# First two rounds of a fused attention and MLP kernel: a half transposed on TensorE, an own buffer for the first x, and a new order on GpSimd

**Trace summary.** One profiled execution on the slowest core, in us unless ns is written; L12 is line 12 of the kernel. 1 busy time (PEld: TensorE's weight loads), 2 busy tenths in 40 slices (PEclk: granted clock), 3 DMA queues, 4 the chain that ended last, 5 costly groups with the idle time before them and its releaser, 6 DMA issues.

```text
span 1174.4 us, 33911 instructions
## 1 busy us (share of the span) xinstructions
PE 1152.8 (98%) x13488; PEld 1065.1 (91%) x13488; DVE 785.7 (67%) x1422; ACT 665.6 (57%) x1273; POOL 788.0 (67%) x533
## 2 busy tenths in 40 slices
PE   7998999999999999999999999999999999999998
PEld 5888999999999999999999999999999999999997
DVE  6776666776666767666766666767666666666664
ACT  3455565555555556565555555556555555555554
POOL 5798857877577785757877577775757877577000
PEclk9899999999999999999999999999999999999999
DMA  6313031310313112031220313112031220311100
GB/s 188 81 37 86 18 97 40 82 53 23 71 40 95 40 40 76 18 95 40 77 58 21 74 40 95 40 40 73 22 95 40 70 65 18 69 40 40 42 15 15
DMA packets 59369, 66.76 MB, mean 57 GB/s; under 512 B 8655, under 2 KB 52431, under 8 KB 57419
## 3 DMA queue, kind: packets, MB, share of 16 engines
q1 hardware_dynamic: 59339, 66.34, 21.5%
HBM read 41.53 MB, written 24.77 MB: 56 GB/s over the span
## 4 chain that ended last, share of the span: by engine, by line
PE 91%; POOL 6%; DMA 1%; DVE 1%; SPq 1%; issue 0%; ACT 0%; DVEq 0%; POOLq 0%; ACTq 0%
PE sums L696 32%; PE work L664 20%; PE work L675 20%; PE sums L699 15%; POOL pool_acc L222 2%; POOL pool_prod L220 2%; PE work L674 2%; PE work L663 2%; DMA turned_dram<-stage 1%; DVE stage L592 1%; DMA x_in<-x_dram 1%; POOL pool_acc L225 0%; POOL pool_acc L213 0%; DMA stage<-turned_dram 0%; POOL pool_prod L214 0%; POOL xt_b L375 0%
## 5 line engine op out<-in xcount | busy, mean ns | idle before, releaser
L696 PE MATMUL sums<-w_out,g_hi 64*128 64x384 f32 x4096 | 624.1, 353 | 3.4 <-DVE g_lo L518 2.9
L513 DVE SCALAR_TENSOR_TENSOR work<-relu,work 128x512 f32<-128x512 f32 x512 | 331.2, 693 | 324.9 <-ACT relu L420 322.7
L699 PE MATMUL sums<-w_out,g_lo 64*128 64x192 f32 x4096 | 534.8, 248 | 0.4 <-issue 0.4
L420 ACT ACTIVATE relu<-work 128x512 f32<-128x512 f32 x512 | 279.5, 601 | 333.7 <-PE work L675 333.1
L696 PEld LDWEIGHTS sums<-w_out,g_hi 64*128 64x128 f32 x4096 | 407.1, 185 | 24.5 <-DVE g_lo L518 2.7
L699 PEld LDWEIGHTS sums<-w_out,g_lo 64*128 64x128 f32 x4096 | 412.8, 188 | 0.0
L425 ACT CAST g_hi<-work 128x512 fp32r<-128x512 f32 x512 | 300.7, 587 | 78.3 <-DVE work L513 75.7
L518 DVE TENSOR_TENSOR g_lo<-work,g_hi 128x512 fp32r<-128x512 f32 x512 | 330.1, 686 | 14.1
L222 POOL TENSOR_TENSOR pool_acc<-pool_acc,pool_prod 128x768 f32<-128x768 f32 x155 | 289.6, 1869 | 0.0
L220 POOL TENSOR_TENSOR pool_prod<-x_in,w_soft 128x768 f32<-128x768 f32 x155 | 242.0, 1561 | 0.1
L663 PE MATMUL work<-xt_a,w_in 64*128 64x512 f32 x762 | 227.3, 404 | 6.9 <-DVE w_in L568 3.7
(11 more groups left out here) (54 smaller groups left out, 998.1 us busy)
## 6 DMA issues: line engine op xcount, KB each, us to landing
x_in<-x_dram SPq DMA_DIRECT2D x60, 336.0 KB, 5.3
turned_dram<-stage SPq DMA_DIRECT2D x31, 384.0 KB, 2.3
out_dram<-out_stage SPq DMA_DIRECT2D x120, 96.0 KB, 1.8
stage<-turned_dram SPq DMA_DIRECT2D x124, 64.0 KB, 1.9
stage<-turned_dram SPq DMA_DIRECT2D x124, 32.0 KB, 1.8
w_raw<-weight_gen_dram SPq DMA_DIRECT2D x60, 56.0 KB, 5.2
w_out_raw<-moe_w_out_dram SPq DMA_DIRECT2D x1, 1152.0 KB, 15.1
x_in<-x_dram SPq DMA_DIRECT2D x2, 384.0 KB, 6.4
```

The lines of the kernel that those rows point to most:

```text
L420: nc.scalar.activation(t.relu[:, m % 2, :], t.work[m % BANKS][:], ACT.Relu, bias=3.0).then_inc(s.relu_ready, 1)
L513: nc.vector.scalar_tensor_tensor(bank[:], t.relu[:, m % 2, :], 6.0, bank[:], ALU.min, ALU.mult).then_inc(s.gated, 1)
L696: nc.tensor.matmul(t.sums[n][:, 0:2 * D], t.g_hi[rows, m % G_SLOTS, n * P:(n + 1) * P], t.w_out[rows, j, :], start=(j == 0 and part == 0), ...
L699: ins = nc.tensor.matmul(t.sums[n][:, D:2 * D], t.g_lo[rows, m % G_SLOTS, n * P:(n + 1) * P], t.w_out[rows, j, 0:D], start=False, stop=las ...
```

**Starting point.**

| | before |
|---|---|
| time, median of 3 | 1174.83 us (1174.79 to 1175.46) |
| profiled execution, its own time | 1176.19 us |
| span of the profile | 1174.4 us |
| TensorE busy | 1152.8 us (98%) |
| VectorE, ScalarE, GpSimd busy | 785.7, 665.6, 788.0 us |
| TensorE between 120 and 375 us | busy for 255.0 of 255 us, granted clock 1.00 |
| ScalarE's wait for the moved second half of round 0 (L429) | 6.6 us |

**Task.**

```python
# x (4, 4096, 192), weight_gen (4, 4096, 8, 7), w_in (192, 2048), w_out (2048, 192), all float32
w = np.exp(weight_gen - np.max(weight_gen, axis=-1, keepdims=True))
w = w / (np.sum(w, axis=-1, keepdims=True) + 1e-09)
x_pad = np.concatenate([np.zeros((B, K - 1, D)), x], axis=1)
x_unf = x_pad[:, idx, :].reshape(B, S, K, H, D // H)      # idx: the K tokens up to each token
y = np.einsum('bshk,bskhg->bshg', w, x_unf).reshape(B * S, D)
h = y @ w_in
out = (h * np.clip(h + 3.0, 0.0, 6.0) / 6.0) @ w_out
```

**Modification.** The second half of round 0 is no longer turned by VectorE and moved through DRAM. TensorE transposes it from pool_acc into the work banks 0 and 1 in two parts at duo 6; ScalarE and VectorE split it from there, as they do with the first half. From duo 6 on every tile uses the bank two further on, and duos 6 and 7 have another order of products. The x of round 0 has a buffer of its own, x_first, whose space serves as out_stage later, so the next x is loaded at once. GpSimd's softmax shift of round 1 stands ahead of the last tap of its first attention, the low parts of round 1's first half ahead of the last tap of the next half's attention, and those of round 1's second half inside round 2's first attention. The maximum, exp and sum of round 1's softmax come one duo earlier, those of exp and sum of round 2 one and two duos later, and the last splits of w_in and w_out are reordered. The stores of round 0 are one transfer each.

The diff, cut to its core. Left out are the new counts of the moves through DRAM, the arguments q and x that go through to bank_of and x_tap, the renamed x_first and x0_loaded at the first loads, and views of tiles.

```diff
@@ -63,15 +63,34 @@
 HI_AT = (12, 5)
-SECOND_MAX_AT, SECOND_EXP_AT, SECOND_SUM_AT, SECOND_TURN_AT = 2, 3, 4, 3
-FIRST_EXP_AT, FIRST_SUM_AT, FIRST_HI_AT = 15, 15, 13
-FIRST_TURN_AT = ({10: range(0, 6)}, TURN_AT[1])
-SPLIT_TAP = 3
+SECOND_MAX_AT, SECOND_EXP_AT, SECOND_SUM_AT = 1, 2, 3
+FIRST_EXP_AT, FIRST_SUM_AT, FIRST_HI_AT = 16, 17, 13
+FIRST_TURN_AT = ({10: range(0, 6)}, {16: range(0, 6)})
+SPLIT_TAP = 6
+
+
+TRANSPOSE_DUO = 6
+TRANSPOSE_PARTS = 2
 def slot(m):
     return (m // TILES) % 2, m % TILES
+
+
+def in_first_round(q):
+
+    return isinstance(q, int) and q == 0
+
+
+def bank_of(q, m):
+
+    return (m if in_first_round(q) and m < 2 * TRANSPOSE_DUO else m + 2) % BANKS
+
+
+def parts_after_transposes(d, second_fill):
+
+    return {(6, 0): [(10, 0)], (6, 1): [(10, 1), (11, 0)], (7, 0): [(11, 1)], (7, 1): [(12, 0)]}[d, second_fill]
...
@@ -86,7 +105,8 @@
 def turns_before(q, d, second_fill):
     ended = (d > HALF_DUOS + 1) + (d > DUOS + 1)
-    return 1 + 2 * (DUOS - 1) * q + 2 * (d - FIRST_DUO) + second_fill - ended
+    transposes = 0 if in_first_round(q) and d < TRANSPOSE_DUO else TRANSPOSE_PARTS
+    return 1 + 2 * (DUOS - 1) * q + 2 * (d - FIRST_DUO) + second_fill - ended + transposes
...
...
     def load_next_x(q):
-        sp.wait_ge(s.attn_ready, attended(q, 1))
+        if not in_first_round(q):
+            sp.wait_ge(s.attn_ready, attended(q, 1))
...
-    def store_first():
-        sp.wait_ge(s.out_staged, GT)
-        sp.dma_start(in_dram(dram.out, D, 0, GT * D), t.out_stage[:, 0, :]).then_inc(s.stored[0], 16)
-
-    def store_second():
-        sp.wait_ge(s.out_staged, 2 * GT)
-        for n in range(GT):
-            for a in range(QUADS):
-                start = (GT + n + a * TOKENS * FB // B) * D
-                sp.dma_start(bass.AP(dram.out.tensor, start, [[TOKENS * D, FB // B], [S * D, B], [1, D]]),
-                             t.out_stage[n * FB:(n + 1) * FB, 1, a * D:(a + 1) * D]).then_inc(s.stored[1], 16)
+    def store_first(half):
+        sp.wait_ge(s.out_staged, GT * (half + 1))
+        sp.dma_start(in_dram(dram.out, D, half * GT * D, GT * D), t.out_stage[:, half, :]).then_inc(s.stored[half], 16)
...
-    sp.sem_inc(s.stored[0], 16 * (GT - 1))
-    sp.wait_ge(s.tap_ready, K)
+    for half in range(2):
+        sp.sem_inc(s.stored[half], 16 * (GT - 1))
     load_next_weights(0)
     load_next_x(0)
-    move(0, 1)
     load_next_weights(1)
+    store_first(0)
     move(1, 0)
-    store_first()
     load_next_x(1)
     load_next_weights(2)
     move(1, 1)
-    store_second()
+    store_first(1)
...
@@ -377,15 +393,18 @@
         pool.wait_ge(s.xt_lo_ready, inputs_split(q, half))
     def attend_half(q, half, before_tap=None):
-        attend(nc.gpsimd, t, t.pool_prod, t.pool_acc, half, s.pool_step,
+        attend(nc.gpsimd, t, t.x_in, t.pool_prod, t.pool_acc, half, s.pool_step,
                ATTN_STEPS * (2 * q + half - 1), s.attn_ready, before_tap)
-    def round_ahead(q, last=False):
+    def round_ahead(q, third=False, last=False):
         pool.wait_ge(s.w_soft_ready, q + 1)
         pool.wait_ge(s.x_loaded, x_loads(q))
         pool.wait_ge(s.block_turned, blocks_turned(q - 1, 0))
-        attend_half(q, 0)
-        x_lo(q - 1, 1)
+        if third:
+            attend_half(q, 0, before_tap=lambda: x_lo(q - 1, 1))
+        else:
+            attend_half(q, 0)
+            x_lo(q - 1, 1)
         pool.wait_ge(s.block_turned, blocks_turned(q - 1, 1))
         attend_half(q, 1)
...
@@ -394,17 +413,22 @@
         if not last:
             softmax_scale(q + 1)
-    softmax_shift(1)
+    pool.wait_ge(s.w_soft_ready, 1)
+    pool.wait_ge(s.x0_loaded, 16 * X0_DMAS)
+    pool.wait_ge(s.x0_rest_loaded, 16)
+    pool.wait_ge(s.tap_ready, K)
+    attend(nc.gpsimd, t, t.x_first, t.pool_prod, t.pool_acc, 1, s.pool_step, 0, s.attn_ready,
+           before_tap=lambda: softmax_shift(1))
     softmax_scale(1)
     pool.wait_ge(s.w_soft_ready, 2)
     pool.wait_ge(s.x_loaded, x_loads(1))
-    attend_half(1, 0, before_tap=lambda: x_lo(0, 1))
-    pool.wait_ge(s.block_turned, blocks_turned(0, 1))
-    attend_half(1, 1)
+    attend_half(1, 0)
+    pool.wait_ge(s.transposed, TRANSPOSE_PARTS)
+    attend_half(1, 1, before_tap=lambda: x_lo(1, 0))
     softmax_shift(2)
-    x_lo(1, 0)
     softmax_scale(2)
-    with pool.Fori(2, PAIRS - 1) as q:
+    round_ahead(2, third=True)
+    with pool.Fori(3, PAIRS - 1) as q:
         round_ahead(q)
     round_ahead(PAIRS - 1, last=True)
...
                              bias=3.0).then_inc(s.relu_ready, 1)
...
-        act.wait_ge(s.moved[half], halves_moved(q, half))
+        act.wait_ge(s.moved[half], halves_moved(q))
         nc.scalar.copy(t.xt_a[:, half, 0, :], moved_a(t, half)).then_inc(s.xt_hi_ready, 1)
         for odd in range(2):
             nc.scalar.copy(block_b(t, half, odd, odd), moved_b(t, half, odd)).then_inc(s.xt_hi_ready, 1)
+    def x_hi_first(half, bank_pair, bank_b):
+        if half == 1:
+            act.wait_ge(s.transposed, TRANSPOSE_PARTS)
+        nc.scalar.copy(by_rows_a(t.xt_a[:, half, 0, :]), banks_a(bank_pair)).then_inc(s.xt_hi_ready, 1)
+        for odd in range(2):
+            nc.scalar.copy(by_rows_b(block_b(t, half, odd, odd)), bank_b(t, odd)).then_inc(s.xt_hi_ready, 1)
+
     def evacuate(q, half, first):
         if not first:
-            act.wait_ge(s.stored[half], stores(q, half))
+            act.wait_ge(s.stored[half], stores(q))
+        elif half == 0:
+            act.wait_ge(s.tap_ready, K)
+            act.wait_ge(s.attn_ready, attended(0, 1))
         for n in range(GT):
             if n % 2 == 0:
...
@@ -447,11 +481,13 @@
             evacuate(q, 1, first)
         if skipped(2 * d, last):
             return
+        if first and d == TRANSPOSE_DUO:
+            x_hi_first(1, turned_pair(t), turned_b)
         relu(q, 2 * d)
         relu(q, 2 * d + 1)
         g_hi(q, 2 * d)
         g_hi(q, 2 * d + 1)
-        if d == HI_AT[1]:
+        if d == HI_AT[1] and not first:
             x_hi(q, 1)
         if d == (FIRST_HI_AT if first else HI_AT[0]) and not last:
             x_hi(q + 1, 0)
@@ -468,21 +504,17 @@
         act.wait_ge(s.w_out_loaded[group > 0], 16)
         nc.scalar.copy(t.w_out[:, TILES_OF[group], 0:D], t.w_out_raw[:, TILES_OF[group], :]).then_inc(s.w_out_hi, 1)
+    splits = {0: [(w_in_hi, 1), (w_out_hi, 1)], 1: [(w_in_hi, 2), (w_out_hi, 2)], 2: [(w_in_hi, 3)],
+              3: [(w_out_hi, 3)]}
     softmax_exp(0)
     w_in_hi(0)
     w_out_hi(0)
     act.wait_ge(s.first_transposed, K)
-    nc.scalar.copy(by_rows_a(t.xt_a[:, 0, 0, :]), banks_a(t.work_all[:, 2 * N:4 * N])).then_inc(s.xt_hi_ready, 1)
-    for odd in range(2):
-        nc.scalar.copy(by_rows_b(block_b(t, 0, odd, odd)), first_b(t, odd)).then_inc(s.xt_hi_ready, 1)
+    x_hi_first(0, t.work_all[:, 2 * N:4 * N], first_b)
     for d in range(FIRST_DUO + DUOS):
         duo(0, d, first=True)
-        if d == 0:
-            w_in_hi(1)
-        if d < GROUPS - 1:
-            w_out_hi(d + 1)
-        if d < GROUPS - 2:
-            w_in_hi(d + 2)
+        for split, group in splits.get(d, []):
+            split(group)
     with act.Fori(1, PAIRS - 2) as q:
         for d in range(FIRST_DUO, FIRST_DUO + DUOS):
             duo(q, d)
...
                                 block_of(t, half, f)).then_inc(s.block_turned, 1)
+
+    def x_lo_first(half, bank_pair, bank_b):
+        dve.wait_ge(s.xt_hi_ready, inputs_split(0, half) - 2 * (1 - half))
+        nc.vector.tensor_tensor(by_rows_a(t.xt_a[:, half, 1, :]), banks_a(bank_pair),
+                                f32(by_rows_a(t.xt_a[:, half, 0, :])), ALU.subtract).then_inc(s.xt_lo_ready, 1)
+        for odd in range(2):
+            dve.wait_ge(s.xt_hi_ready, inputs_split(0, half) - 1 + odd)
+            nc.vector.tensor_tensor(by_rows_b(block_b(t, half, odd, 1 - odd)), bank_b(t, odd),
+                                    f32(by_rows_b(block_b(t, half, odd, odd))), ALU.subtract).then_inc(s.xt_lo_ready, 1)
     def evacuate(q, half):
...
-        nc.vector.tensor_tensor(by_head(t.tap[:, k % TAP_BUFS, :]), x_tap(t, 0, k), w_tap(t, 0, k),
+        nc.vector.tensor_tensor(by_head(t.tap[:, k % TAP_BUFS, :]), x_tap(t.x_first, 0, k), w_tap(t, 0, k),
                                 ALU.mult).then_inc(s.tap_ready, 1)
     w_in_lo(0)
-    dve.wait_ge(s.xt_hi_ready, 1)
-    nc.vector.tensor_tensor(by_rows_a(t.xt_a[:, 0, 1, :]), banks_a(t.work_all[:, 2 * N:4 * N]), f32(by_rows_a(t.xt_a[:, 0, 0, :])),
-                            ALU.subtract).then_inc(s.xt_lo_ready, 1)
-    for odd in range(2):
-        dve.wait_ge(s.xt_hi_ready, 2 + odd)
-        nc.vector.tensor_tensor(by_rows_b(block_b(t, 0, odd, 1 - odd)), first_b(t, odd),
-                                f32(by_rows_b(block_b(t, 0, odd, odd))), ALU.subtract).then_inc(s.xt_lo_ready, 1)
+    x_lo_first(0, t.work_all[:, 2 * N:4 * N], first_b)
     w_out_lo(0)
     splits = {0: [(w_in_lo, 1), (w_out_lo, 1)], 1: [(w_in_lo, 2)], 2: [(w_out_lo, 2)],
```

(103 more changed lines are left out.)

**Effect.** The edit saved 0.66% of the run time.

| | before | after |
|---|---|---|
| time, median | 1175.14 us (1174.79 to 1175.53) | 1167.39 us (1166.96 to 1168.06) |
| ratio, 95% interval | | 0.9934 (0.9922 to 0.9947) |
| span of the profile | 1174.4 us | 1165.7 us |

What follows compares the result with a forecast made beforehand. TensorE, gapless in full rounds, was taken as the bound, carrying the first 110 us to the end. Waits 7.9 plus clock 4.1 make 12.0; less 1.7 and 0.5, about 10 us off 1174.8: 1165 us, between 1161 and 1170.

Steps and rivals of the forecast that it cites:

- the first gap: First 110 us: TensorE waits at most 2.5 us for a late g_lo, plus 1.6 us of low clock; the change removes it.
- the transposes: Start of the kernel: 32 transposes added to TensorE's own path, costing 1.7 us at most.
- second gap: TensorE waits 3.2 us for GpSimd's low part of round 1's first half, plus 1.6 us of low clock; the change removes it.
- x loaded at once and no low parts of round 0: On GpSimd: next x loads while it attends, round 0's low parts go, so round 1's attention ends some 7 us earlier.
- the first second half no longer goes through DRAM: Round 0's moved second half: skipping DRAM removes the cause of TensorE's wait of at most 2.5 us for g_lo.
- the bank rule: At duo 6: it uses duo 5's banks and must wait for its g_lo, some 0.5 us by estimate.
- the reordering of the splits: w_in's last low part comes a duo earlier, removing a TensorE wait of at most 2.2 us and 0.9 us of clock.
- The clock: After each of three TensorE gaps the granted clock is low (0.77, 0.59, 0.60), costing 4.1 us in sum.
- The other side: At duo 6: transposes wait behind GpSimd's first attention; if 12 us late, TensorE stops, kernel takes 1178 us; slower given 0.03.

**Why the prediction was right, and where it was not.**

The forecast was 1165 us (1161 to 1170), faster; measured were 1167.39 us against 1175.14 us. The direction and the range held. The terms did not all hold, and for the first gap the forecast named a cure that wasn't needed. Part of the fit is luck: the sum counted the transposes too dear and the new use of the banks too cheap.

**The main cause.** The gain is that of two gaps of TensorE in the first 110 us. The one at 59 to 67 us cost 2.5 us of waiting and 1.6 us at a low clock, the one at 99 to 107 us cost 3.2 us and 1.6 us. After the change neither is there: the kernel is 3.8 us ahead at duo 6, 4.8 us at duo 15 and 9.6 us at duo 20. The costs of the two gaps, 8.9 us, stood in the forecast's sum as they were, and both were saved.

The first gap goes because ScalarE, ahead of duo 6, no longer waits 6.6 us for the second half of round 0 to come through DRAM: TensorE transposes that half, and with the transposition alone the gap was gone.

The second gap goes because GpSimd's low parts of round 1's first half are ready at 91.4 us in place of 102.4 us. Put back behind the attention in a kernel with the early load of x and without the transposition, they were ready at 98.5 us, TensorE waited 4.5 us, and the kernel took 6.4 us more (1170.83 us in place of 1164.40 us). With the transposition alone, that is with GpSimd's old order and the late load of x, they were ready at 96.9 us and TensorE still waited 2.4 us for them. The forecast gave another reason: x loaded at once and no low parts of round 0, so that GpSimd's attention of round 1 ends some 7 us earlier. Its first half ended 9.2 us earlier (67.8 and 77.1 us), its second, which now has the low parts within it, 1.8 us (96.8 and 98.6 us). Whether the new place of the low parts is needed in the changed kernel wasn't run. By an estimate it isn't: with the transposition alone GpSimd began that attention at 50.1 us, in the changed kernel at 45.7 us; 96.9 us less these 4.5 us is 92.4 us, and TensorE asked for the low parts at 94.5 us.

**The first gap: the forecast took "the first second half no longer goes through DRAM" as the cure.** It is one cure (with it alone the gap was gone), and not one that is needed. With the own buffer, the early load, the softmax and GpSimd's new order, but without the transposition and with the old banks and the old order of the splits, the kernel took 1164.40 us, 3.0 us less than the whole change, with the half still going through DRAM. The way through DRAM had been slow because the load of the next x waited for the same attention and went out ahead of it: SyncE waited 7.1 us for the turned half's write to land, and 2.0 us once x was loaded early. With only that load put back in its old place the write took 7.3 us, ScalarE waited 7.0 us for the half, the gap was back, and the kernel took 1171.48 us, 7.1 us more; in the profiles 6.2 us of it open there. So the own buffer for the first x, whose early load the prediction named but gave no price, carries the gain at duo 6 when the half goes through DRAM; in the changed kernel the transposition has taken that place. The transposition without the rest was worth 4.3 us (1171.29 us against 1175.62 us). With the rest, it adds nothing: the best kernel with it took 1164.52 us, the one without it 1164.40 us.

The Trainium skill, "DMA: Bandwidth & Descriptors", section "Two DMAs through the same engine are not ordered", says that within one queue of one DMA engine descriptors start in order but are pipelined. By that rule a write of 384 KB issued behind four loads of 336 KB starts behind them on each engine that they share. The trace shows the landing, not the start, and fits it: 7.5 us from issue to landing, and 2.3 us as the median of all such writes.

**The term that was mis-sized: the bank rule, "some 0.5 us by estimate".** From duo 6 on the changed kernel fills the banks that duo 5 has just used, and TensorE waited 2.2 us for duo 5's g_lo. VectorE had no idle time in its list there, and the change had put its last low part of w_out (2.3 us) ahead of duo 5. With that one operation behind duo 5 the kernel took 1164.52 us, 2.9 us less, and the wait at the fill was gone. The forecast took the reordering of the splits as a pure gain (2.2 us of waiting for w_in and 0.9 us of clock), less the 0.5 us: 2.6 us. Of the waits nothing came: that for w_in had gone, and another of 2.2 us ended at 52.1 us. What came is the clock, 1.00 between 47 and 55 us where it had been 0.77 and 0.80. Its 0.9 us were reckoned wrongly, as 0.23 of 4 us: TensorE was busy for only 1.83 of them, which makes 0.4 us, and the rest counts the wait twice; the next 4 us at 0.80, 0.8 us, were left out. So by estimate the pair gave 1.2 us of its 2.6 us. That is part of the 2.4 us by which the forecast missed.

**The transposes, "32 and 1.7 us at most".** There are 16: two parts of four column blocks and two row halves. They took 0.24 us and 0.23 us of TensorE's time, from the start of each part to the next product. The bound was safe and the count twice too high; the sum held 1.2 us too much for them, which made up for most of the 1.7 us that the use of duo 5's banks cost beyond its 0.5 us.

**The clock.** The forecast took a low clock behind each gap as part of its price, and the rows bear that out: 0.57 behind the gap at 59 us in the kernel with the late load, 0.50 and 0.84 behind the 4.5 us gap at 95 us. After the wait of 2.2 us that ended at 52.1 us the clock stayed at 1.00, so not each gap costs one. The length alone doesn't tell: with the last low part of w_out moved, a wait of 2.2 us ended at 40.5 us, and the clock was 0.50 from 42.4 to 45.4 us. The Trainium skill, "TensorE: Matmul & The Clock Gate", Part 1, says that this gate has two levels, 1.2 and 2.4 GHz. The 0.50 of a whole stretch is the lower one here, and values between fit as means over both.

**The other side, "the transposes stand behind GpSimd's first attention, and that is late".** It was not. GpSimd ended that attention at 41.5 us, TensorE came to the transposes at 47.4 us. A smaller cousin of it was there: ScalarE's exp of round 1 stands in its list and waits for GpSimd's shift, 3.1 us in two profiles. This hides what comes sooner ahead of duo 3: with the load of the next x held back until w_out had landed, which took 14.1 us in place of 18.4 us, duo 1 came 2.3 us sooner, duo 3 only 0.2 us, and the time was 1167.17 us. GpSimd began 1.0 us later in that profile, for no reason that the edit gives, so how much is hidden stays rough.

Still open: the transposition with the last low part of w_out moved reaches 1164.52 us, the way through DRAM with the early load 1164.40 us. Whether either can go below that wasn't tried. Nor is it known why TensorE is idle for 1.1 to 1.7 us once between 1000 and 1150 us in the kernels with the transposition, and for 0.5 us at most in the others.

**What to carry to other kernels.**

When a transfer on the critical path is slow, look at what was issued on the same queue just ahead of it before replacing the path. A buffer that lets the bulk load go earlier may cure it alone. When a change makes an engine use a buffer again sooner, the price is whatever stands ahead of the releasing operation in the releasing engine's list, so read that list and move the work that nobody waits for yet behind it. And test each part of a bundle alone and left out: here two parts cured the same gap, and the place of one split cost 2.9 us.

**What the runs showed of the hardware.**

- A write of 384 KB from the same queue landed after 2.3 us (median) and after 7.3 to 7.5 us when four loads of 336 KB had been issued just ahead of it.
- The landing of w_out's 1152 KB took 18.4 and 18.7 us in two profiles with the early load of x, but 15.6 and 14.8 us in two others with it, and 14.1 to 15.9 us in the four without it or with it held back. Both long landings had the load behind them; what decides isn't shown.
- TensorE's clock in the first 32 us differs from profile to profile in a way that the change doesn't explain: between 16 and 24 us 0.81 and 0.77 in the kernel before, 1.00 and 1.00 both in the kernel with the transposition alone and in the one without it. The spans differ by this too, so the times are compared by their medians.
- A TensorE wait of 2.2 us that ended at 52.1 us was followed by a granted clock of 1.00; one of 2.2 us that ended at 40.5 us, in the kernel with one split moved, by 0.50 from 42.4 to 45.4 us.
- In the changed kernel eight transposes of blocks of 64x128 float32 took together 0.23 to 0.24 us of TensorE's time between products.
